# Streaming the moving operands of a two-layer expert network in two mutually inverse column orders

### What is the reference?

```python
x_unf = x_pad[:, idx, :].reshape(B, S, K, H, group)          # B 2, S 4096, K 7 taps, H 8 heads
x = np.einsum('hk,bskhg->bshg', w, x_unf).reshape(B*S, 192)   # w = softmax(weight): a causal convolution
h = x @ moe_w_in;  g = np.maximum(0.01 * h, h);  x = g @ moe_w_out        # 192 -> 2048 -> 192
h = x @ moe2_w_in; g = np.where(h >= 1, h, np.where(h <= -1, 0, (h + 1)**2 / 4))
out = g @ moe2_w_out                                                      # 192 -> 2048 -> 192
```

### What does the change do?

Every product still reads its 512 columns once and writes them to PSUM in sequence. In the first products the moving operand is now read as column 0, 256, 1, 257 and so on: after each four-byte column the read jumps 1,024 bytes forward, or almost as far back. In the second products the moving operand is read as column 0, 2, 4 and so on, and then 1, 3, 5: a step of 8 bytes. The first order shuffles the tokens within `hidden`, `g_hi` and `g_lo`, and the second puts them back before they reach `acc_edge` and `acc_main`. Weights, waits, the order of the products and the other engines' instructions stay as they are.

```diff
+            def halves_in_turn(tile):
+
+                return tile.rearrange("p (a b) -> p b a", a=2)
+
+            def evens_then_odds(tile):
+
+                return tile.rearrange("p (b a) -> p a b", a=2)
...
-                    nc.tensor.matmul(h[:], w_main[l][top, 0, cols], op_hi[l][b][top, :], start=True, stop=False)
+                    nc.tensor.matmul(h[:], w_main[l][top, 0, cols], halves_in_turn(op_hi[l][b][top, :]), start=True, stop=False)
...
-                    nc.tensor.matmul(h[:], w_main[l][bottom, 0, cols], op_lo[l][b][bottom, :], start=False, stop=False)
+                    nc.tensor.matmul(h[:], w_main[l][bottom, 0, cols], halves_in_turn(op_lo[l][b][bottom, :]), start=False, stop=False)
...
-                w, hi, lo = w_out[l][top, k], g_hi[k % SLOTS][top, :], g_lo[k % SLOTS][top, :]
+                w = w_out[l][top, k]
+                hi, lo = evens_then_odds(g_hi[k % SLOTS][top, :]), evens_then_odds(g_lo[k % SLOTS][top, :])
...
-                w, hi, lo = w_out[l][bottom, k], g_hi[k % SLOTS][bottom, :], g_lo[k % SLOTS][bottom, :]
+                w = w_out[l][bottom, k]
+                hi, lo = evens_then_odds(g_hi[k % SLOTS][bottom, :]), evens_then_odds(g_lo[k % SLOTS][bottom, :])
...
-                w, hi, lo = w_out[l][:, c, P:2 * P], hi_of(n, c)[:], lo_of(n, c)[:]
+                w, hi, lo = w_out[l][:, c, P:2 * P], evens_then_odds(hi_of(n, c)[:]), evens_then_odds(lo_of(n, c)[:])
```

More of the change, by code:

```diff
@@ L499, in top_first @@
                         pe.wait_ge(g_ready, k - SLOTS + 1)
-                    nc.tensor.matmul(h[:], w_main[l][top, 0, cols], op_hi[l][b][top, :], start=True, stop=False)
+                    nc.tensor.matmul(h[:], w_main[l][top, 0, cols], halves_in_turn(op_hi[l][b][top, :]), start=True, stop=False)
                 elif i == 1:
-                    nc.tensor.matmul(h[:], w_main[l][top, 0, cols], op_lo[l][b][top, :], start=False, stop=False)
+                    nc.tensor.matmul(h[:], w_main[l][top, 0, cols], halves_in_turn(op_lo[l][b][top, :]), start=False, stop=False)
                 elif i == 2:
-                    nc.tensor.matmul(h[:], w_main[l][top, 1, cols], op_hi[l][b][top, :], start=False, stop=False)
+                    nc.tensor.matmul(h[:], w_main[l][top, 1, cols], halves_in_turn(op_hi[l][b][top, :]), start=False, stop=False)
                 else:
-                    done = nc.tensor.matmul(h[:], w_edge[l][top, i - 3, cols], op_edge[l][b][top, :],
+                    done = nc.tensor.matmul(h[:], w_edge[l][top, i - 3, cols], halves_in_turn(op_edge[l][b][top, :]),
                                             start=False, stop=False)
@@ L517, in bottom_first @@
                     pe.wait_ge(hidden_top_made, CHUNKS * n + c + 1)
-                    nc.tensor.matmul(h[:], w_main[l][bottom, 0, cols], op_hi[l][b][bottom, :], start=False, stop=False)
+                    nc.tensor.matmul(h[:], w_main[l][bottom, 0, cols], halves_in_turn(op_hi[l][b][bottom, :]), start=False, stop=False)
                 elif i == 1:
-                    nc.tensor.matmul(h[:], w_main[l][bottom, 0, cols], op_lo[l][b][bottom, :], start=False, stop=False)
+                    nc.tensor.matmul(h[:], w_main[l][bottom, 0, cols], halves_in_turn(op_lo[l][b][bottom, :]), start=False, stop=False)
                 elif i == 2:
-                    nc.tensor.matmul(h[:], w_main[l][bottom, 1, cols], op_hi[l][b][bottom, :], start=False, stop=False)
+                    nc.tensor.matmul(h[:], w_main[l][bottom, 1, cols], halves_in_turn(op_hi[l][b][bottom, :]), start=False, stop=False)
                 elif i == 3:
@@ L526, in bottom_first @@
                         pe.wait_ge(op1_ready, n + 1)
-                    done = nc.tensor.matmul(h[:], w_edge[l][bottom, 0, cols], op_edge[l][b][bottom, :],
+                    done = nc.tensor.matmul(h[:], w_edge[l][bottom, 0, cols], halves_in_turn(op_edge[l][b][bottom, :]),
                                             start=False, stop=last)
@@ L533, in bottom_first @@
                         pe.wait_ge((op1_top_ready, op2_top_ready)[l], t + 1)
-                    nc.tensor.matmul(h[:], w_edge[l][bottom, 1, cols], op_top[l][b][bottom, :],
+                    nc.tensor.matmul(h[:], w_edge[l][bottom, 1, cols], halves_in_turn(op_top[l][b][bottom, :]),
                                      start=False, stop=True).then_inc(hidden_ready, 1)
@@ L619, in whole_main @@
                 last = c == CHUNKS - 1
-                w, hi, lo = w_out[l][:, c], hi_of(n, c)[:], lo_of(n, c)[:]
+                w, hi, lo = w_out[l][:, c], evens_then_odds(hi_of(n, c)[:]), evens_then_odds(lo_of(n, c)[:])
                 pe.wait_ge(g_hi_ready, CHUNKS * n + c + 1)
```

### What does the profiler show before the change?

How to read it: one execution, slowest core, us unless ns; L and a number is a source line. 1 busy time by engine, 2 the same in 40 slices (tenths; PEclk the granted TensorE clock), 3 DMA queues, 4 the chain that set the end, 5 groups by cost and what they waited for, 6 DMA issues and landing times.

```text
span 1122.2 us, 25759 instructions
## 1 busy us (share of the span) xinstructions
PE 1117.6 (100%) x9758; PEld 1102.8 (98%) x9758; DVE 897.8 (80%) x1512; ACT 799.1 (71%) x1476; POOL 53.8 (5%) x86
## 2 busy tenths in 40 slices
PE   9999999999999999999999999999999999999998
PEld 8889999999999999999999999999999999999998
DVE  7888877788778887788878888887788877888665
ACT  6878677586775857768577675866758677686786
POOL 7451000000000000000000000000000000000000
PEclk9999999999999999999999999999999999999999
DMA  6330100101001010010100101010010100100001
GB/s 143 103 76 2 27 4 2 30 2 29 2 1 30 1 30 1 3 28 1 29 1 11 21 1 30 1 15 16 1 30 1 26 6 1 30 1 15 1 1 29
DMA packets 112872, 21.95 MB, mean 20 GB/s; under 512 B 104048, under 2 KB 112752, under 8 KB 112752
## 3 DMA queue, kind: packets, MB, share of 16 engines
q1 hardware_dynamic: 110192, 19.81, 9.6%
q10 hardware_dynamic: 2560, 0.52, 0.2%
HBM read 14.02 MB, written 6.29 MB: 18 GB/s over the span
## 4 chain that ended last, share of the span: by engine, by line
PE 100%; DVE 0%; ACT 0%; issue 0%
PE hidden L506 11%; PE hidden L500 7%; PE hidden L504 7%; PE hidden L502 7%; PE acc_main L570 7%; PE acc_main L574 7%; PE acc_main L572 7%; PE acc_edge L564 7%; PE acc_edge L561 7%; PE acc_main L602 3%; PE acc_main L600 3%; PE acc_main L598 3%; PE hidden L520 3%; PE hidden L522 3%; PE hidden L518 3%; PE hidden L527 3%
## 5 line engine op out<-in xcount | busy, mean ns | idle before, releaser
L786 ACT CAST g_hi<-g 128x512 fp32r<-128x512 f32 x510 | 299.5, 618 | 267.2 <-PE acc_main L602 198.5
L1090 DVE TENSOR_TENSOR g_lo<-g,g_hi 128x512 fp32r<-128x512 f32 x510 | 335.1, 690 | 93.9 <-ACT g_hi L786 89.1
L1084 DVE SCALAR_TENSOR_TENSOR g<-hidden,pre 128x512 f32<-128x512 f32 x256 | 176.7, 690 | 101.5 <-ACT pre L774 96.1
L506 PE MATMUL hidden<-op_edge,w_edge 64*128 64x512 f32 x768 | 255.8, 386 | 0.0
L518 PE MATMUL hidden<-op_hi,w_main 64*128 64x512 f32 x512 | 197.9, 387 | 0.0
L500 PE MATMUL hidden<-op_hi,w_main 64*128 64x512 f32 x512 | 197.9, 386 | 0.0
L522 PE MATMUL hidden<-op_hi,w_main 64*128 64x512 f32 x512 | 197.9, 386 | 0.0
L527 PE MATMUL hidden<-op_edge,w_edge 64*128 64x512 f32 x512 | 197.7, 386 | 0.0
L520 PE MATMUL hidden<-op_lo,w_main 64*128 64x512 f32 x512 | 197.7, 386 | 0.0
L502 PE MATMUL hidden<-op_lo,w_main 64*128 64x512 f32 x512 | 197.7, 386 | 0.0
L504 PE MATMUL hidden<-op_hi,w_main 64*128 64x512 f32 x512 | 197.7, 386 | 0.0
(11 more groups left out here) (143 smaller groups left out, 2784.8 us busy)
## 6 DMA issues: line engine op xcount, KB each, us to landing
x_in<-in_x_dram SPq DMA_DIRECT2D x65, 64.0 KB, 2.2
out_dram<-y_main SPq DMA_DIRECT2D x60, 64.0 KB, 1.8
stage<-in_moe_w_out_dram SPq DMA_DIRECT2D x16, 192.0 KB, 2.9
x_in_edge<-in_x_dram SPq DMA_DIRECT2D x66, 32.0 KB, 1.9
stage<-in_moe_w_in_dram SPq DMA_DIRECT2D x32, 64.0 KB, 2.4
out_dram<-y_edge SPq DMA_DIRECT2D x32, 64.0 KB, 1.8
stage<-in_moe_w_in_dram SPq DMA_DIRECT2D x15, 128.0 KB, 2.4
x_in<-in_x_dram ACTq DMA_DIRECT2D x3, 64.0 KB, 3.3
```

What stands on the lines that cost most here:

```text
L506: done = nc.tensor.matmul(h[:], w_edge[l][top, i - 3, cols], op_edge[l][b][top, :], start=False, stop=False)
L786: nc.scalar.copy(hi_of(n, c)[:], g[c % SLOTS][:]).then_inc(g_hi_ready, 1)
L1090: nc.vector.tensor_tensor(lo_of(n, c)[:], g[c % SLOTS][:], hi_of(n, c)[:].bitcast(F32), ALU.subtract).then_inc(g_lo_ready, 1)
```

### How fast was the old version?

| what | value |
|---|---|
| time, median of 3 (lowest to highest) | 1123.27 us (1123.05 to 1124.24) |
| span of the profiled execution | 1122.2 us |
| granted TensorE clock, mean | 1.000 |
| PE busy | 1117.6 us (100%), 9758 products |
| PEld busy (weight loads) | 1102.8 us (98%) |
| DVE busy | 897.8 us (80%) |
| ACT busy | 799.1 us (71%) |
| POOL busy | 53.8 us (5%) |
| chain of work that ended last | PE 100% |

### Faster or slower?

The kernel now needs 49.2% more time.

The changed kernel takes 1676.86 us (median of 4, 1675.86 to 1677.88) against 1123.16 us before, measured side by side: a ratio of 1.4925, 95% interval 1.4904 to 1.4946. It is slower by 553.7 us. That is 374 us short of the 2051 us that were forecast, and between them and the 1123 us of a change that costs nothing.

The account below looks back on a forecast made before the run. TensorE's column streaming was taken as the bound: 17 of 19 pairs, 213 ns longer, over 256 blocks add 928 us to 1123 us, giving 2051 us. Range: 1123.3 us if alternation is free, partial costs between; about 2160 us if both orders halve the rate.

Parts of the forecast that it names:

- Bound and lack of slack: Whole kernel: TensorE's column streaming bounds it; only some 13 ns of a 226.4 ns pair is not streaming, so slowing is paid in full.
- Which order pays: Moving-operand reads: the 8-byte step in second products costs nothing; alternation over 1,024 bytes in first products halves the rate.
- The rival that the alternation costs nothing: First products: the read path holds a line of either half at once; time stays at 1123.3 us; chance a quarter.
- How a pair goes: Pairs of products: 17 of 19 hold a first product and run at its pace, 213 ns longer; the fast partner gains nothing.
- the rule of the slower partner: Pairs of products: issued in turn, so each pair runs at its slow product's pace, 213 ns longer.
- The size of the halving itself: Slowed products: 512 columns at one a cycle of 2.4 GHz are 213 ns, the time added by half rate.
- its full sum: Whole kernel: 17 x 256 x 0.213 = 928 us added to 1123 us, 2051 us.

### Why was the prediction right in its direction and wrong in its mechanism?

**Cause of the outcome.** The second products (into `acc_edge` and `acc_main`), which read every other four-byte column (a step of 8 bytes), stream at half rate: 0.45 us from one to the next in the upper or the lower 64 rows of the array, in place of 0.226 us. With this order alone the kernel took 1712.9 us against 1123.3; with the alternation between the tile's halves in the first products (into `hidden`) alone it took 1103.9 us; with the two orders exchanged, 1616.3 us, and the half rate moved to the first products. So the order by itself is shown to be the cause, wherever it is used.

**Bound and lack of slack: right.** The prediction said that TensorE's column stream bounds the kernel and that a slower stream is paid in full. After the change PE is busy for 1669.3 of 1674.1 us at a granted clock of 1.00, its 2.4 GHz level, and 256 blocks of 38 products at 2.16 us more each (6.46 in place of 4.30 us) explain 553 of the 553.7 us.

**Which order pays: the failed step.** The prediction took the step of 8 bytes as free and the jump of 1,024 bytes as halving the rate, "because each column lands far from the one before it". It is the other way round. Alternating over 1,024 bytes is as quick as any order that was measured (0.216 us from product to product), and the near step halves the rate. The price was set by the distance of a jump, and the runs do not bear that out: in the second products alone, steps of 8, 12 and 16 bytes took 1713, 1702 and 1729 us, and neighbours in pairs with the pairs 32 bytes apart 1736 us, while turns between two places 64 bytes apart took 1104 us, as did turns over 1,024 bytes in the first products alone, and turns over 1,024 bytes with a step of 8 bytes within each half took 1123 us. The rival that the alternation costs nothing, which the prediction gave a quarter, was right about the alternation; but it too took the step of 8 bytes as free, and no case of the prediction put the cost on that step alone.

The Trainium skill, "SBUF — State Buffer", section "Door 1: The DMA port swizzle", says that two hits in a 16-byte line of SBUF keep full bandwidth and that each change of line pays. This case disagrees twice: the step of 8 bytes, two columns to such a line, runs at 0.45 us, and the alternation, a new line with every column, at 0.216 us. The measurement decides.

**How a pair goes: the second failed step.** In this kernel TensorE works on two products side by side, one in the upper and one in the lower 64 rows of the array. The prediction let the slower product of each such pair set the pace of both row halves and counted 17 of 19 pairs at 213 ns more, 928 us in all. The issue order does not hold the halves together that tightly: the upper rows ran nine first products in 1.96 us while the lower ones started four second products. Each half takes the sum of its own products, 9 x 0.218 + 10 x 0.45 = 6.46 us, so only ten in nineteen were slowed, and the nine firsts ran slightly faster. The same sum gave 1618 us for the two orders exchanged, before that kernel was run, and it took 1616.3 us. Had the seconds been named rightly, the rule of the slower partner would still have charged 18 of 19 pairs, 18 x 256 x 0.213 = 982 us, against 554 measured. The size of the halving itself, 213 ns for 512 columns, was about right: 0.45 - 0.226 = 0.224 us.

**Luck.** The prediction let the time lie anywhere from no cost (1123 us) to its full sum (2051 us). 1676.9 us falls in between by luck: the cost was put on the wrong products and then charged to almost every pair.

**What stays open.** Why some orders halve the rate is not shown. All the slow orders are single sweeps with jumps of 8, 12 or 16 bytes, or of 28 bytes between pairs; all the fast ones out of sequence take turns between two places, with almost all jumps of 60 bytes or more. So distance and turns were never tried apart: no run has a single sweep in far steps, or turns between places closer than 64 bytes. A theory that a read brings two neighbouring columns was refuted: with neighbours kept in pairs the kernel took 1736 us. Why turns between two sequences beat one sequence by some 10 ns a product (and turns with a step of 8 bytes do not) was not tried either. Nor was it measured how far the two row halves can drift apart: in each block both have the same sum, nine first and ten second products.

### What carries over to other kernels?

Where TensorE's stream is the bound, a moving operand of four-byte columns read with a step of 8 to 16 bytes can cost as much as twice the columns; turns between two places 64 or 1,024 bytes apart cost nothing here, so an order that must be shuffled is better tried that way first. When two row halves of the array are fed in turn, add up each half's own products over a block; do not charge every pair with its slower member unless a trace shows the halves in step. An order and its inverse cancel in the result, not in the price.

### What did the runs show that was not expected?

Turns between two sequences are slightly faster than one plain sequence: with turns between the tile's halves in the first products alone, and with turns over 64 bytes in the second products alone, the kernel took 1103.9 us where the kernel in sequence took 1123.3 and 1124.3 us (ratio 0.9828, interval 0.9812 to 0.9845, for the first of the two; the other was timed once). The distance from start to start falls from 0.226 to 0.216 us, close to the 213 ns that the prediction estimated for 512 columns at one a cycle of 2.4 GHz.
